# A decay mask made on the chip from two products of factors and a triangle

**Profiler page.** One profiled execution on the slowest core, in us unless ns is written; L12 is line 12 of the kernel. 1 busy time (PEld: TensorE's weight loads), 2 busy tenths in 40 slices (PEclk: granted clock), 3 DMA queues, 4 the chain that ended last, 5 costly groups with the idle time before them and its releaser, 6 DMA issues.

```text
span 552.7 us, 7881 instructions
## 1 busy us (share of the span) xinstructions
PE 547.6 (99%) x2940; PEld 450.8 (82%) x2940; DVE 397.5 (72%) x605; ACT 276.4 (50%) x455; POOL 179.1 (32%) x207
## 2 busy tenths in 40 slices
PE   8999999999999999999999999999999999999997
PEld 7877777888888888888888888888888888888886
DVE  2776666888978777778666566778788888877653
ACT  2566463766877877766223432544534444434211
POOL 2623310017765666600000000007666777600000
PEclk9999999999999999999999999999999999999999
DMA  8764541223122211222234223232224112221522
GB/s 306 288 246 156 210 151 48 98 83 103 57 78 71 74 50 67 77 78 76 84 106 140 90 83 108 77 114 78 75 77 152 59 58 76 76 78 51 178 76 77
DMA packets 24902, 58.46 MB, mean 106 GB/s; under 512 B 2080, under 2 KB 2080, under 8 KB 24864
## 3 DMA queue, kind: packets, MB, share of 16 engines
q1 hardware_dynamic: 24864, 57.95, 31.2%
HBM read 54.79 MB, written 3.15 MB: 105 GB/s over the span
## 4 chain that ended last, share of the span: by engine, by line
PE 98%; DMA 1%; DVE 0%; ACT 0%; issue 0%; SPq 0%
PE psum L968 31%; PE psum L970 30%; PE psum L969 30%; PE psum L911 3%; PE psum L962 2%; PE psum L929 1%; PE psum L949 1%; DMA qk_lead<-qk_in 1%; PE psum L1031 1%; DVE probs_lead L692 0%; ACT g_c L598 0%; SPq L346 0%
## 5 line engine op out<-in xcount | busy, mean ns | idle before, releaser
L968 PE MATMUL psum<-g_hi,w_out 128*128 128x512 f32 x384 | 150.1, 391 | 0.0
L969 PE MATMUL psum<-g_lo,w_out 128*128 128x512 f32 x384 | 149.4, 389 | 0.0
L970 PE MATMUL psum<-g_hi,w_out 128*128 128x512 f32 x384 | 149.4, 389 | 0.0
L797 DVE TENSOR_TENSOR sums_h<-psum,sums_h 128x512 f32<-128x512 f32 x96 | 64.5, 686 | 44.2 <-PE psum L970 44.2
L458 POOL TENSOR_TENSOR sums<-stage 128x256 f32<-128x256 f32 x16 | 15.3, 956 | 240.3 <-DMA stage<-weights_in 240.3
L968 PE MATMUL psum<-form_hi,w_in 128*128 128x512 f32 x224 | 87.1, 389 | 0.0
L969 PE MATMUL psum<-form_lo,w_in 128*128 128x512 f32 x224 | 87.1, 389 | 0.0
L970 PE MATMUL psum<-form_hi,w_in 128*128 128x512 f32 x224 | 87.1, 389 | 0.0
L968 PEld LDWEIGHTS psum<-g_hi,w_out 128*128 128x128 f32 x384 | 72.1, 188 | 15.9 <-issue 1.2
L970 PEld LDWEIGHTS psum<-g_hi,w_out 128*128 128x128 f32 x384 | 72.1, 188 | 15.0
L969 PEld LDWEIGHTS psum<-g_lo,w_out 128*128 128x128 f32 x384 | 72.1, 188 | 14.8
(11 more groups left out here) (99 smaller groups left out, 795.1 us busy)
## 6 DMA issues: line engine op xcount, KB each, us to landing
stage<-weights_in SPq DMA_DIRECT2D x80, 512.0 KB, 3.8
qk<-qk_in SPq DMA_DIRECT2D x16, 256.0 KB, 3.4
kv<-kv_in SPq DMA_DIRECT2D x6, 512.0 KB, 3.5
qk_lead<-qk_in SPq DMA_DIRECT2D x8, 256.0 KB, 6.8
kv_lead<-kv_in SPq DMA_DIRECT2D x4, 512.0 KB, 7.5
out_t<-raw_b SPq DMA_DIRECT2D x8, 256.0 KB, 4.6
out_t<-g_c SPq DMA_DIRECT2D x4, 256.0 KB, 2.1
table<-table_in SPq DMA_DIRECT2D x1, 518.0 KB, 4.6
```

The source lines that it names most:

```text
L797: dve.tensor_tensor(to, a, b, op).then_inc(combined, 1)
L968: pe.matmul(to, w[0], x[0], start=start, stop=False)
L969: pe.matmul(to, w[0], x[1], start=False, stop=False)
L970: return pe.matmul(to, w[1], x[0], start=False, stop=stop)
```

**Old kernel.**

- median of 3 runs: 555.04 us (554.98 to 555.19)
- profiled execution, its own time: 554.53 us
- span of the profiled execution: 552.7 us
- TensorE matmul, busy: 547.6 us, 99% of the span
- VectorE / ScalarE / GpSimd, busy: 72% / 50% / 32%
- chain that ended last: 98% TensorE, 1% DMA
- first product of the first layer starts: 24.94 us
- table loads in the queue: 518 KB and 256 KB, issued at 1.64 and 2.58 us
- granted TensorE clock, mean: 0.999

**Reference program.**

```python
for t in range(S):
    state = gamma[None, :, None, None] * state + np.einsum('bhd,bhe->bhde', k[:, :, t], v[:, :, t])
    y[:, :, t] = scale * np.einsum('bhd,bhde->bhe', q[:, :, t], state)
...
h = x @ w_in                                                # layer 1
g = np.maximum(h, 0.0) + np.log1p(np.exp(-np.abs(h)))
x = g @ w_out
h = x @ w_in                                                # layer 2
g = h * np.clip(h + 3.0, 0.0, 6.0) / 6.0
return g @ w_out
```

**Patch.** The mask is no longer loaded. Eight rows of factors per head (`gamma ** -n` by key, `gamma ** n * scale` by query) are loaded into a tile of 128 rows that GpSimd has set to zero. TensorE makes two products of 128x512 from it, into two PSUM banks, after the products over zeros and before the scores of chunk 0. VectorE multiplies each with a triangle of zeros and ones (loaded, 128 columns) into the mask. The small decays with the triangle (128 rows of 140 columns, 72 KB) and the factors (8 rows of 1152 columns, 37 KB) are issued by ScalarE. The products over zeros are eight ahead of the mask's products instead of six, and three after the scores of chunk 0 instead of eight.

```diff
-WARM_UP = 6
-FILL = 8
+WARM_UP = 8
+FILL = 3
...
             load_qk(0)
-            load_table(T_MASK, T_WIDTH, mask_landed)
             load_kv(0)
-            load_table(T_QDEC, T_MASK, q_decay_landed)
+            sp.dma_start(table[:, T_QDEC:T_MASK], table_in[:, 0:IN_DECAYS]).then_inc(q_decay_landed, 16)
             load_qk(1)
...
+            pool.memset(factors[:, :], 0.0).then_inc(factors_zeroed, 1)
             for g in range(CHUNKS):
...
                 if g == 0:
-                    pool.wait_ge(mask_landed, 16)
+                    pool.wait_ge(decays_landed, 16)
                 decay_k(g)
...
+            act.dma_start(table[:, T_KDEC:T_WIDTH], table_in[:, IN_DECAYS:IN_FACTORS]).then_inc(decays_landed, 16)
+            act.wait_ge(factors_zeroed, 1)
+            act.dma_start(factors[0:H, :], table_in[0:H, IN_FACTORS:IN_WIDTH]).then_inc(factors_landed, 16)
             act.preload_act_table_set("natural_log_exp_and_others")
             round_x(0)
...
-            dve.wait_ge(mask_landed, 16)
+            dve.wait_ge(decays_landed, 16)
+            for half in range(2):
+                dve.wait_ge(mask_product_done, half + 1)
+                dve.tensor_tensor(mask[:, half * BANK:(half + 1) * BANK].rearrange("p (a i) -> p a i", a=PAIRS),
+                                  mask_product[half].rearrange("p (a i) -> p a i", a=PAIRS),
+                                  causal.to_broadcast([P, PAIRS, C]), ALU.mult).then_inc(mask_ready, 1)
             dve.wait_ge(zeroed, 1)
+            dve.wait_ge(mask_ready, 2)
             for g in range(EARLY):
...
             keep_busy(WARM_UP)
+            pe.wait_ge(factors_landed, 16)
+            for half in range(2):
+                pe.matmul(mask_product[half], factors[:, 0:C], factors[:, C + half * BANK:C + (half + 1) * BANK],
+                          start=True, stop=True).then_inc(mask_product_done, 1)
             score(0)
             keep_busy(FILL)
             read_out(0)
```

More of the change, by code:

```diff
@@ L69 @@
 T_SDEC = T_KDEC + H
-T_WIDTH = T_SDEC + PAIRS
+T_CAUSAL = T_SDEC + PAIRS
+T_WIDTH = T_CAUSAL + C
+IN_DECAYS = PAIRS * C
+IN_FACTORS = IN_DECAYS + H + PAIRS + C
+FACTORS = C + H * C
+IN_WIDTH = IN_FACTORS + FACTORS
 def decay_tables():
@@ L77, in decay_tables @@
     n = np.arange(C)
-    lag = n[None, :] - n[:, None]
-    mask = np.where(lag >= 0, gamma[:, None, None] ** np.maximum(lag, 0), 0.0) * scale
     by_row = gamma.reshape(PAIRS, 2).repeat(D, axis=1).T
[L81 to L85, removed]
+    table = np.zeros((P, IN_WIDTH), np.float64)
+    table[:, 0:IN_DECAYS] = (by_row[:, :, None] ** (n + 1) * scale).reshape(P, PAIRS * C)
+    decays = table[:, IN_DECAYS:IN_FACTORS]
+    decays[:, 0:H] = gamma[None, :] ** (C - 1 - n[:, None])
+    decays[:, H:H + PAIRS] = gamma.reshape(2, PAIRS).repeat(D, axis=0) ** C
+    decays[:, H + PAIRS:] = n[None, :] >= n[:, None]
+    by_key, by_query = table[0:H, IN_FACTORS:IN_FACTORS + C], table[0:H, IN_FACTORS + C:].reshape(H, H, C)
+    for column, h in enumerate(np.arange(H).reshape(PAIRS, 2).T.reshape(-1)):
+        by_key[h] = gamma[h] ** -n
+        by_query[h, column] = gamma[h] ** n * scale
     return table.astype(np.float32)
@@ L119, in retention_ffn_kernel @@
             table = sb("table", [P, T_WIDTH], at=att)
-            sb("gap", [P, 5616 + 2 * PAIRS * D - PAIRS * C], at=att)
+            factors = sb("factors", [P, FACTORS], at=att)
+            sb("gap", [P, 5616 + 2 * PAIRS * D - PAIRS * C - C - FACTORS], at=att)
             aged = sb("aged", [P, PAIRS, D], at=att)
@@ L157, in retention_ffn_kernel @@
         k_decay = table[:, T_KDEC:T_SDEC].rearrange("p (h e) -> p h e", e=1)
-        s_decay = table[:, T_SDEC:T_WIDTH].rearrange("p (a e) -> p a e", e=1)
+        s_decay = table[:, T_SDEC:T_CAUSAL].rearrange("p (a e) -> p a e", e=1)
+        causal = table[:, T_CAUSAL:T_WIDTH].rearrange("p (e i) -> p e i", e=1)
         acc = [psum[:, n, :] for n in range(KC)]
@@ L176, in by_half @@
             return t[:, :].rearrange("p (e m) -> p e m", e=2)
+        mask_product = [psum[:, 3, :], psum[:, 4, :]]
         def update(g):
@@ L213, in linear @@
             return lin[:, k, :] if k < 2 else g_c[:, 2 * p + 3 - k, :]
-        mask_landed = sem("mask_landed")
+        factors_zeroed = sem("factors_zeroed")
+        factors_landed = sem("factors_landed")
+        decays_landed = sem("decays_landed")
         q_decay_landed = sem("q_decay_landed")
@@ L223, in retention_ffn_kernel @@
         consts_ready = sem("consts_ready")
+        mask_product_done = sem("mask_product_done")
+        mask_ready = sem("mask_ready")
         first_q_dec_ready = sem("first_q_dec_ready")
@@ L352, in load_kv @@
                 sp.dma_start(source(g)[1][:, cols], kv_in[g // NC, g % NC, :, cols]).then_inc(landed(g, 2)[0], 16)
-            def load_table(first, last, landed):
-                sp.dma_start(table[:, first:last], table_in[:, first:last]).then_inc(landed, 16)
             def load_plain(layer, f):
```

**Forecast.** TensorE was taken to bound the kernel almost to its end, with only the first 11 us mattering. The first read-out would end near 10.0 instead of 10.91 us, 0.9 to 1.0 us earlier, giving 554.0 us, range 553.0 to 555.9.

**Effect.** The kernel needs nearly the same time, 0.29% more.

| | before | after |
|---|---|---|
| median | 554.94 us (22 executions) | 556.66 us (22 executions) |
| lowest to highest | 554.31 to 555.45 | 554.18 to 558.70 |
| profiled execution, its own time | 554.53 | 555.28 |
| its span | 552.7 | 553.5 |

The ratio is 1.0029, 95% interval 1.0020 to 1.0039. The executions of before lie within 1.2 us, those of after within 4.5 us, with nine from 554.18 to 555.74 and thirteen from 556.31 to 558.70. The profiled execution is one of the nine, so the trace alone doesn't show the whole loss. In most executions the time is 1.8 to 2.1 us longer than the span; the slowest, 558.70 us, has a span of only 555.2, so 3.5 us of it lie outside the span.

The account below looks back on a forecast made before the run.

Parts of the forecast that it names:

- With unbroken work from 1.2 us I expect the faster pace for most of them.: Mask products and scores on TensorE: mostly fast, products ending at 7.0 us, scores at 8.1 to 8.2.
- 3.1 us were forecast for both products: Both mask products while TensorE is slow: 1.6 us each, four times 0.39 us; about 1.8 us for both otherwise.
- end near 5.1 us, by when I expect the factors.: Start of TensorE's chain: eight products over zeros at 0.49 us each end near 5.1 us, with the factors landed.
- 1.6 us of them are pure wait.: Before chunk 0's read-out: eight products over zeros, 3.12 us, set its start at 9.89; 1.6 us is waiting.
- The other side that was named: First chunk: late factors, idle TensorE, slow products and scores; read-out near 12.1 us, time 556.2 us; slower given 0.20.
- A shift of the first chunk passes through to the end: Whole kernel: read-out 0.9 to 1.0 us earlier, and the rest shifts with it nearly unchanged.
- VectorE's mask multiplications hide behind the scores: First chunk: VectorE's two mask multiplications run behind TensorE's scores, adding no time of their own.
- 410 KB less were loaded: First loads: about 410 KB fewer at 396 GB/s, so everything behind them lands some 1.0 us earlier.

**Why the prediction was wrong.**

It forecast 554.0 us with a range of 553.0 to 555.9; the median is 556.66.

**The main cause.** The mask products and the scores now stand one behind the other on TensorE's path in the first microseconds, and the moment at which TensorE's granted clock rises differs from execution to execution. Two executions of the changed kernel were traced. In one the first record of the granted clock, at 2.4 GHz, begins at 5.41 us, and the two products of 128x512, begun at 6.69 us, took 1.98 us. In the other it begins at 9.79 us, and the same products took 3.72 us, although the factors had landed 0.44 us earlier; the span is 1.3 us longer. With 14 instead of 8 products over zeros ahead of them, ten executions lay between 555.07 and 556.08 us; with 2, the products took 3.78 us, the scores 1.99 us, and four executions lay between 556.66 and 557.99 us. The changed kernel mixes the two: of its 22 executions, nine lie from 554.18 to 555.74 and thirteen from 556.31 to 558.70 us. So its median is 1.7 us above before: some 0.7 us (555.37 against 554.66, with fourteen ahead) remain where the clock seems to rise in time in each execution, and up to 3.1 us (557.78 against 554.72, with two ahead) are lost where it doesn't.

| traced execution | products over zeros ahead | clock's first record begins | mask products | scores | span |
|---|---|---|---|---|---|
| before | 6 | 9.13 us | none | 2.08 us | 552.7 us |
| changed | 8 | 5.41 | 1.98 us, from 6.69 | 1.16 | 553.5 |
| changed, second trace | 8 | 9.79 | 3.72, from 6.25 | 1.16 | 554.8 |
| changed, 14 ahead | 14 | 6.59 | 1.88, from 6.97 | 1.16 | 554.2 |
| changed, 2 ahead | 2 | 11.96 | 3.78, from 6.47 | 1.99 | 556.0 |
| changed, 8 after the scores | 8 | 5.21 | 1.98, from 7.08 | 1.16 | 555.1 |
| changed, eight rows of factors loaded first | 8 | 5.17 | 2.09, from 4.89 | 1.16 | 552.3 |
| before with the two new counts | 8 | 5.38 | none | 1.37 | 552.6 |

In all eight the rows ahead of that record run at the slow pace and those behind it at the fast one. In the trace of before, for one, products over zeros that follow one another go from 213 to 111 ns between starts at 9.13 us. For the time ahead of the first record the traces have no reading of the clock, and a 1.00 that the view of stretches prints there is none.

**"With unbroken work from 1.2 us I expect the faster pace for most of them."** This is the step that failed. The pace was taken as a matter of how long TensorE has worked, the same in each execution. After the same 3.78 us of products over zeros the clock rose at 5.41 us in one execution and not before 9.79 us in another. The wait that broke the work isn't the point either: the mask products were fast behind waits of 1.72 and 2.11 us, during which the clock had risen, and slow behind one of 1.28 us, during which it hadn't. With the factors in time and no wait at all the traced execution had fast products too, but the executions lay between 554.12 and 559.37 us. What else sets the moment no run here shows. The slow pace was also sized too low: 3.1 us were forecast for both products, 3.72 and 3.78 us measured, because the price, 0.39 us for a product over zeros, was read from a row in which the clock rose before the end. The Trainium skill, page "TensorE: Matmul & The Clock Gate", section "Part 1: The HAM clock gate", says that one and the same kernel has more slow products in one run than in another; products of 1.98 and 3.72 us in two traces of one program agree. The same page of the Trainium skill, section "Seeing it yourself", warns that the clock's records are not to be fully trusted on trn2; here the first record and the durations agree in all eight traces.

**The eight products over zeros "end near 5.1 us, by when I expect the factors."** Of the two halves the first held (the products over zeros end at 4.97 us), the second, which the forecast didn't work out, did not. The load is issued at 1.82 us, because the zeroing takes 1.06 us ahead of it, and lands between 6.2 and 7.1 us in the four traces in which TensorE waited for it (two of the changed kernel, one with 2 products ahead, one with 8 after the scores). The mask products then start 1.1 to 2.0 us later than the 5.1 us of the forecast. By the traces this accounts for the 0.7 us that are left in executions at the fast pace: the profiled ones took 555.28 against 554.53 us, with the read-out of chunk 0 begun at 10.77 instead of 9.82 us. With the zeroing left out and the factors issued first, TensorE didn't wait, and an execution at the fast pace took 554.15 us. Its steps came as forecast (products to 6.98 us, forecast 7.0; scores to 8.08, forecast 8.1 to 8.2; `probs` to 9.54, forecast 9.4 to 9.5), but the first layer began only 0.44 us earlier than before, not 0.9 to 1.0.

**"1.6 us of them are pure wait."** Mis-sized. The wait between the end of `probs` and the read-out was read as time to be had. With the two counts alone changed in the kernel before, the read-out began 0.85 us earlier in the traced execution, but the loads of the mask, the keys and the values came next, and the first layer began 0.15 us earlier. The median rose by 0.5 us (555.21 against 554.66), which this trace, of one of the faster executions, doesn't explain. It does show that the slow pace was nearly free in the kernel before: the clock's first record begins at 5.38 instead of 9.13 us and the scores take 1.37 instead of 2.08 us, and little came of it, because the loads had to land anyway.

**The other side that was named.** Late factors with products and scores at the slow pace: 556.2 us. Slow mask products fit the upper group, more than half of the 22 executions (its one trace, of 557.27 us, had slow products and fast scores). With two products over zeros ahead both were slow, and the read-out ended near 14.4 us (13.19 + 1.17) instead of the 12.1 named: the mask products began at 6.47 us and not at 5.1, and took 3.78 us and not 3.1. A slower time was given a chance of 0.20; the forecast had both paces from one trace of before and none of how they vary between executions.

**What held.** A shift of the first chunk passes through to the end: the later start is 0.74 us at the first product of the first layer and 0.75 us in the time. VectorE's mask multiplications hide behind the scores: `probs` begins behind these in each trace of the changed kernel. 410 KB less were loaded, but that v of chunk 0 lands 1.0 us earlier isn't shown: the decay of its keys, which waits for it, begins between 6.75 and 8.02 us in the six traces without the mask's load and at 8.15 and 9.07 us in the two with it. In the profiled execution it was 0.4 us earlier, and nothing could use it.

**Open:** what besides the work ahead sets the moment at which the clock rises; why the longest span of the changed kernel, 556.7 us, exceeds the 556.2 us of the kernel with two products ahead; and why the kernel with eight rows of factors reaches a span of 557.6 us (559.37 us). The 558.70 us of the changed kernel's slowest execution are another matter: its span is 555.2 us, and the rest lies outside it.

**What to carry to other kernels.**

Work that is put on the path in the first microseconds costs what TensorE's early pace makes of it, and that pace can differ between executions of one program: read several executions before a trace is believed, and look at their spread, not only at the median. Replacing a load by products had something to gain here only where the products ran fast and their own small load landed in time, and then it was 0.4 us of the span in the one trace; a small load that is issued late beside a full queue took 4.4 to 5.2 us here. An idle stretch in front of a step isn't a gain until the loads behind it have been followed too. And a clock reading printed for a stretch is worth what records stand behind it: where the durations of equal rows disagree with it, look for the first record.

**What the runs showed of the hardware that was not expected.**

- Products over zeros that nobody reads made the kernel faster and steadier: 557.78 us with two, 555.87 to 556.66 us with eight (two sets of executions), 555.37 us with fourteen.
- TensorE's granted clock rose to 2.4 GHz at 5.41 us in one execution and at 9.79 us in another of the same program, after the same 3.78 us of products over zeros. On the two sides of it the same product rows took 592 and 1061 ns (medians of the four rows).
- A wait of TensorE for 1 to 2 us ahead of the products did not decide their pace: fast behind 2.11 us, slow behind 1.28 us. In the first the clock's record began at 5.21 us, 0.2 us after TensorE had stopped, and the products from 7.08 us were still fast.
- A load of 37 KB from ScalarE took 4.82 us: issued at 1.82 us behind another load of the same queue, its first row moved at 4.11 us and its last at 5.99 us, beside a SyncE queue that moved 176 packets from 5.5 to 6.7 us. Issued first, at 0.74 us, all its eight rows had begun to move by 2.10 us.
